# An attention and mixture kernel on one core: the first tile's weight splitting, scores and w_out x phi products in another order

**Profile.** One profiled execution on the slowest core, in us unless ns is written; L12 is line 12 of the kernel. 1 busy time (PEld: TensorE's weight loads), 2 busy tenths in 40 slices (PEclk: granted clock), 3 DMA queues, 4 the chain that ended last, 5 costly groups with the idle time before them and its releaser, 6 DMA issues.

```text
span 529.7 us, 15871 instructions
## 1 busy us (share of the span) xinstructions
PE 508.4 (96%) x6604; PEld 385.3 (73%) x6604; DVE 444.1 (84%) x824; ACT 401.4 (76%) x775; POOL 0.2 (0%) x4
## 2 busy tenths in 40 slices
PE   8889999999999999999999999999999999999982
PEld 7657777877787787778777877877787777645452
DVE  5797989999999999999999999999999999652143
ACT  1868979888988988898889889888988898612032
POOL 0000000000000000000000000000000000000000
PEclk9999999999999999999999999999999999999997
DMA  8982374244113121312231231223131226999997
GB/s 343 421 316 64 130 257 157 77 173 165 56 62 101 48 96 61 103 43 86 76 86 58 62 101 62 83 61 103 42 100 63 82 82 264 412 409 409 408 410 312
DMA packets 23399, 85.31 MB, mean 161 GB/s; under 512 B 2592, under 2 KB 2720, under 8 KB 21408
## 3 DMA queue, kind: packets, MB, share of 16 engines
q1 hardware_dynamic: 23184, 84.09, 43.5%
q10 hardware_dynamic: 144, 0.20, 0.1%
HBM read 77.99 MB, written 6.29 MB: 159 GB/s over the span
## 4 chain that ended last, share of the span: by engine, by line
PE 87%; DMA 4%; DVE 3%; ACT 2%; issue 2%; SPq 1%; DVEq 0%
PE hb L409 17%; PE hb L411 16%; PE hb L410 16%; PE gb L339 9%; PE sl L456 4%; PE at L339 4%; PE mb L433 4%; PE at L362 3%; PE at L386 3%; DMA place<-w 2%; DMA g<-w_in 2%; PE at L598 1%; PE hb L598 1%; PE mb L441 1%; PE sl L345 1%
## 5 line engine op out<-in xcount | busy, mean ns | idle before, releaser
L409 PE MATMUL hb<-w_hi,x_hi 128*128 128x512 f32 x384 | 162.5, 423 | 0.0
L411 PE MATMUL hb<-w_hi,x_lo 128*128 128x512 f32 x384 | 151.9, 396 | 0.0
L410 PE MATMUL hb<-w_lo,x_hi 128*128 128x512 f32 x384 | 151.3, 394 | 0.0
L715 ACT ACTIVATE hs<-hb 128x512 f32<-128x512 f32 x96 | 57.3, 597 | 49.4 <-PE hb L411 48.1
L411 PEld LDWEIGHTS hb<-w_hi,x_lo 128*128 128x128 f32 x384 | 72.2, 188 | 17.8
L409 PEld LDWEIGHTS hb<-w_hi,x_hi 128*128 128x128 f32 x384 | 72.2, 188 | 14.2 <-issue 0.2
L410 PEld LDWEIGHTS hb<-w_lo,x_hi 128*128 128x128 f32 x384 | 72.5, 189 | 12.0
L928 DVE SCALAR_TENSOR_TENSOR qq<-h,few,ab 128x512 f32<-128x512 f32 x96 | 71.7, 747 | 10.8 <-ACT h L717 10.7
L933 DVE SCALAR_TENSOR_TENSOR tt<-tt,cst,hs 128x512 f32<-128x512 f32 x96 | 72.1, 751 | 3.4
L722 ACT ACTIVATE qq<-qq,few 128x512 f32<-128x512 f32 x96 | 70.2, 731 | 5.7 <-DVE qq L928 4.3
L943 DVE SCALAR_TENSOR_TENSOR g<-tt,cst,qq 128x512 f32<-128x512 f32 x96 | 71.3, 746 | 2.5 <-ACT qq L726 0.5
(11 more groups left out here) (154 smaller groups left out, 543.0 us busy)
## 6 DMA issues: line engine op xcount, KB each, us to landing
place<-w SPq DMA_DIRECT2D x60, 512.0 KB, 10.2
v_in<-v_windows SPq DMA_DIRECT2D x24, 520.0 KB, 3.8
kw<-k_windows SPq DMA_DIRECT2D x24, 512.0 KB, 4.6
qT<-q_t SPq DMA_DIRECT2D x24, 256.0 KB, 2.7
wout<-w_out_t SPq DMA_DIRECT2D x4, 1024.0 KB, 14.3
wout<-w_out SPq DMA_DIRECT2D x4, 1024.0 KB, 6.6
g<-w_in SPq DMA_DIRECT2D x3, 1024.0 KB, 9.2
out_dram<-o_c SPq DMA_DIRECT2D x6, 512.0 KB, 5.6
```

The source lines that it names most:

```text
L409: mm(o, x_hi[:, p, xs], w_hi[:, f, kd, :], start=kd == 0, stop=False)
L410: mm(o, x_hi[:, p, xs], w_lo[:, f, kd, :], start=False, stop=False)
L411: i = mm(o, x_lo[:, p, xs], w_hi[:, f, kd, :], start=False, stop=kd == KD - 1)
```

**Timings so far.**

| | before |
|---|---|
| median of 3 runs | 532.05 us |
| profiled execution | 531.5 us, span 529.7 us |
| TensorE matmul busy | 508.4 us (96%) |
| VectorE busy | 444.1 us (84%) |
| ScalarE busy | 401.4 us (76%) |

**Computes.**

```python
# attention per head: 32 queries see 16 keys to the left, 8 to the right and 8 memory keys
scores = scale * q_c @ k_full.T;  a = softmax(scores);  x = a @ v_full      # x: 3072 x 512
h = x @ w_in                                                                # 512 x 2048
P = a[0] + a[1] * h + a[2] * h**2 + a[3] * h**3
Q = 1.0 + abs(b[0]) * abs(h) + abs(b[1]) * h**2
g = P / (Q + 1e-6);  y = g @ w_out                                          # 2048 x 512
logits = y @ phi                                                            # 3072 x 32
d = softmax(logits, over tokens);  slot_input = d.T @ y                     # 32 slots, 4 for each of 8 experts
slot_out[e] = relu(slot_input[e] @ w1[e]) @ w2[e]
out = softmax(logits, over slots) @ slot_out
```

**Change tried.** The load of the third w_in block is issued before q and k of tile 1. ScalarE writes w_hi of blocks 1 to 3 in two halves, and VectorE writes every w_lo in two halves. ScalarE's block 1 now stands before x_hi of tile 0, and the first half of VectorE's block 1 before x_lo of tile 0. On TensorE the scores of tile 1 move from before the first hidden block of tile 0 to behind it, with three more spin matmuls instead; the first two w_out x phi products of tile 0 move from behind its last hidden block to the middle of it, before the transposes of tile 1. On ScalarE the copy of Wp in step 2 moves ahead of the ln and exp of tile 1's last block. The semaphore counts follow.

```diff
@@ -276,8 +276,8 @@
             load_w_in(0)
             load_v(0)
             load_w_in(1)
+            load_w_in(2)
             load_qk(1)
-            load_w_in(2)
             load_w_in(3)
             load_v(1)
             for kd in range(KD):
@@ -397,7 +397,7 @@
             def hidden(b, t, f, kds=range(KD)):
                 n, p = b * T + t, t % 2
                 if isinstance(n, int) and n == 0:
-                    pe.wait_ge(w_lo_done, f + 1)
+                    pe.wait_ge(w_lo_done, 2 * f + 2)
                 if f == 0 and kds[0] == 0:
                     pe.wait_ge(x_hi_done, n + 1)
                     pe.wait_ge(x_lo_done, n + 1)
@@ -489,6 +489,8 @@
                 here, nxt, prev, prev2, nxt2 = (tile(o) for o in (0, 1, -1, -2, 2))
                 if here:
                     hidden(*here, 0)
+                if first:
+                    scores(*nxt)
                 if second:
                     wp_product(2)
                 if n == 2:
@@ -525,15 +527,15 @@
                     spin_drain(b, t, 1)
                 if here:
                     hidden(*here, 3, range(0, KD // 2))
+                if first:
+                    wp_product(0)
+                    wp_product(1)
                 if nxt:
                     x_transposes(*nxt)
                 if prev and not drain:
                     g_transposes(*prev, 3)
                 if here:
                     hidden(*here, 3, range(KD // 2, KD))
-                if first:
-                    wp_product(0)
-                    wp_product(1)
                 if second:
                     wp_turns()
                 if drain:
@@ -555,8 +557,7 @@
             attend(0, 0)
             spin(5, sl, acc)
             x_transposes(0, 0)
-            scores(0, 1)
-            spin(3, sl, acc)
+            spin(6, sl, acc)
             for t in range(T):
                 step(0, t)
             for b in range(1, B - 1):
@@ -777,11 +778,11 @@
                 here, nxt, prev, prev2 = (tile(o) for o in (0, 1, -1, -2))
                 if drain:
                     part_copy(*prev2)
+                if known and n == 2:
+                    wp_copy()
                 if prev:
                     inverse(FC * n - 1, 1)
                     inverse2(FC * n - 1, 1)
-                if known and n == 2:
-                    wp_copy()
                 if prev2 and 2 < n < N:
                     part_copy(*prev2)
                 if here:
@@ -829,12 +830,14 @@
 
             def w_high(f):
                 act.wait_ge(win_ready[f], 16)
-                A(w_hi[:, f, :, :], w_raw[f], ACT.Copy).then_inc(w_hi_done, 1)
+                for half in range(2):
+                    ks = slice(2 * half, 2 * half + 2)
+                    A(w_hi[:, f, ks, :], w_raw[f][:, ks, :], ACT.Copy).then_inc(w_hi_done, 1)
 
             softmax_exp(0, 0)
             pT_copy(0, 0)
+            w_high(1)
             x_high(0, 0)
-            w_high(1)
             w_high(2)
             act.wait_ge(const_ready, 16)
             act.wait_ge(consts_done, 6)
@@ -1021,12 +1024,15 @@
                 dve.wait_ge(win_ready[f], 16)
                 V.tensor_copy(w_hi[:, f, :, :], w_raw[f]).then_inc(w_hi_first, 1)
 
-            def w_low(f):
-                if f == 0:
-                    dve.wait_ge(w_hi_first, 1)
-                else:
-                    dve.wait_ge(w_hi_done, f)
-                V.tensor_tensor(w_lo[:, f, :, :], w_raw[f], w_hi[:, f, :, :].bitcast(f32), ALU.subtract).then_inc(w_lo_done, 1)
+            def w_low(f, halves=(0, 1)):
+                for half in halves:
+                    ks = slice(2 * half, 2 * half + 2)
+                    if f == 0:
+                        dve.wait_ge(w_hi_first, 1)
+                    else:
+                        dve.wait_ge(w_hi_done, 2 * f - 1 + half)
+                    V.tensor_tensor(w_lo[:, f, ks, :], w_raw[f][:, ks, :], w_hi[:, f, ks, :].bitcast(f32), ALU.subtract
+                                    ).then_inc(w_lo_done, 1)
 
             V.memset(nm[:, :], -NEG).then_inc(consts_done, 1)
             V.memset(acc[:, :], 0.0).then_inc(consts_done, 1)
@@ -1040,8 +1046,9 @@
             w_high(0)
             w_low(0)
             o_norm(0, 0)
+            w_low(1, (0,))
             x_low(0, 0)
-            w_low(1)
+            w_low(1, (1,))
             w_low(2)
             dve.wait_ge(consts_done, 6)
             for t in range(T):
```

**Predicted.** The prediction took TensorE to bound the kernel, busy without a gap from 76 to 430 us. Its terms, 1.1 + 1.9 + 0.6 = 3.6 us, gave 528.5 us, between 527.1 and 530.4.

**Outcome.** Run time went down by 0.58%.

| | before | after |
|---|---|---|
| median | 531.75 us (5 runs, the 3 above among them) | 528.73 us (5 runs, 527.4 to 529.32) |
| ratio | | 0.9942, 95% interval 0.9929 to 0.9954 |
| profiled execution | 531.5 us, span 529.7 us | 529.32 us, span 527.4 us |
| TensorE matmul busy | 508.4 us | 509.8 us |

The change makes the kernel 3.0 us faster. The page after, in the same views as before: the 40 slices (13.2 us each) and the engines of the chain that ended last.

The account below looks back on a forecast made before the run.

Parts of the forecast that it names:

- That it reaches the end: TensorE, busy without a gap from 76 to 430 us, passes tiles 0 to 2's savings on; last-stage weight loads move along.
- The copy of Wp: At tile 2, the copy moved ahead of the ln and exp lets TensorE go on about 0.6 us sooner.
- The products: Two w_out x phi products, 1.92 us, put into the 1.85 us wait before tile 1's transposes, vanish almost wholly: 1.9 us.
- first term: Tile 1's attention comes 1.1 us sooner, at 26.4 instead of 27.55 us.
- The sooner chain: Tile 1's softmax starts some 2.2 us sooner, ScalarE takes half back, so its attention comes 1.1 us sooner.
- the forecast 2.2: Tile 1's softmax, at 21.46 us before, starts some 2.2 us sooner, after its scores end at about 19.2.
- The sooner load: Third w_in block loaded before tile 1's q and k, plus w_in work in idle time: its remainder done by about 19.
- The rival, later q and k of tile 1: Landing 3 us later than the first hidden block needs, they stall TensorE before the second: about 533 us; slower, chance 0.03.

**Why the prediction was right.**

The forecast was 528.5 us, a gain of 3.6 us made up of 1.1 for a sooner start of tile 1's chain, 1.9 for the two w_out x phi products and 0.6 for the copy of Wp. Measured were 528.73 us and a gain of 3.0.

**The main cause.** TensorE has no slack from tile 1 to the last tile, and the change takes waits of TensorE out of the first tiles: its last hidden block starts 2.9 us sooner, and the time fell by 3.0 us (531.75 to 528.73). The larger part is the move of the two w_out x phi products (1.92 us of matmuls) into the wait before tile 1's transposes: alone it made the kernel 1.5 us faster (interval 0.7 to 2.2), and undone alone it moved tile 1's first hidden block from 34.45 to 35.80, 1.35 us, and the time from 528.73 to 529.77. The copy of Wp ahead of the ln and exp took away a wait of 0.57 us. The rest, about a microsecond, is VectorE reaching the softmax of tile 1 sooner (20.43 instead of 21.46 us) and passing 0.94 us of that on. Together they are 1.35 + 0.6 + 0.94 = 2.9 us, what the logits of tile 0 show.

**That it reaches the end: right.** The forecast was that TensorE, busy without a gap from 76 to 430 us, passes on what it saves, and that the weight loads of the last stage move with it. The 2.89 us at the logits of tile 0 were still 2.9 at the last hidden block, and the last stage's weight loads were issued from 416.88 us on instead of 419.78, 2.9 sooner. The last ones before the output landed 2.5 sooner, and in the profiled pair the end came 2.3 sooner (span 529.7 to 527.4).

**The copy of Wp, forecast 0.6 us: right.** With the copy put back the wait of 0.57 us before the logits returned, and the way there from tile 1's first hidden block grew from 21.49 to 22.12 us.

**The products, forecast 1.9 us: right in mechanism, too large.** The forecast took the wait as it stood in the kernel before, 1.85 us. But its own first term made VectorE earlier, and that shortens the same wait: with the rest of the change in place and the products left behind the hidden block, the wait was 1.26 us. The products last 1.92, so they overfill it and hold the transposes back by some 0.5 us. Undoing the move costs 1.35 us, not 1.9. Two terms that end at one wait can't both be taken in full.

**The sooner chain, forecast 1.1 us at tile 1's attention: nearly the size, by another path, and so in part luck.** The attention came only 0.38 us sooner (27.55 to 27.17). The forecast let ScalarE's part of the last w_in block take back half of what the softmax gained; it took all of it, and the exp of tile 1 started at 23.09 us instead of 22.90. But the attention is not what tile 1's transposes wait for. VectorE works from the softmax on without a gap and comes to the normalising of tile 1's x at 29.72 us (30.66 before), when the attention has been done since 28.03. So VectorE's own order carries the gain: the last step of that normalising starts at 30.15 instead of 31.09, 0.94 us sooner.

**Why the softmax gained 1.03 us and not the forecast 2.2.** The forecast started tile 0's first hidden block at about 15.5 us; it started at 16.49. Block 1's data landed only at 13.13 us, ScalarE's two halves took 2.00 us, and x_hi, which stands behind them now, slid from 14.19 to 15.04. The scores of tile 1, which stand behind that hidden block, ended at 20.32 instead of the forecast 19.2, and VectorE, done with the third block's remainder at 19.75 and not by 19, waited 0.68 us for them. With ScalarE's and VectorE's work on block 1 behind x again the first hidden block started at 15.43, as forecast. Yet the kernel took 528.27 us, no measurable gain: VectorE now reached the softmax only at 20.09, and TensorE ran ahead and waited 1.08 us for k of tile 2, which landed at 33.3 us when issued at 20.72 and at 33.7 when issued at 19.66. So the loss is covered by a second limit, just as late.

**The sooner load as the reason for the earlier softmax: less than half of it.** The forecast named the sooner load of the third block and work in idle time, and left the halves out. With that load alone put back the kernel took 528.46 us and the softmax moved by 0.46 us of the 1.03, and with the scores put back as well it took 528.86 us: in time neither can be told from the whole change. What helps without them is the split in halves: with the load at its old place VectorE starts its part of the block 1.09 us after ScalarE instead of 1.95. No run had the halves alone, or all but the halves, so their size is read from the traces and not from a time.

**The rival, later q and k of tile 1: the delay came, the wait didn't.** The forecast's way to a slower kernel was that q and k of tile 1, behind 1 MB more, hold up TensorE before the second hidden block. k landed at 17.6 us instead of 14.8, but with the scores behind the first hidden block it was wanted at 19.46, and TensorE reached them without a wait. In the old place the scores are the ones in danger: in two executions with k landing at about 15.0 TensorE waited 1.32 and 1.50 us, and its clock fell to half for some 3 us. How often that meets the kernel before isn't known, so it may have a part in the 3.0 us between the medians; in its one trace the clock stayed at 1.00 there, and the 2.9 us at the last hidden block hold without it.

**What to carry to other kernels.**

Where one engine is busy without a gap through the long middle of a kernel, each microsecond of its waits in the ramp-up is very nearly a microsecond of the total (here 2.9 us at the last hidden block, 2.3 of the profiled span and 3.0 of the median), and independent work placed in such a wait pays what is left of the wait, not the work's own length. When a change both shortens a wait and fills it, size the filling by the wait that the shortening leaves. Follow each wait to the engine that ends it: tile 1's transposes hung on VectorE's own order, not on the attention just before them. Before a chain is made still earlier, look for the next load that it will meet: here a transfer behind 4 MB in its queue landed at 33.05 to 33.7 us whether it was issued at 16.15 or at 20.72.

**What the runs showed of the hardware.**

TensorE's clock can fall after a short wait in the ramp-up. After waits of 1.32 and 1.50 us for k, from 13.6 or 13.8 to 15.1 us, the granted clock was 0.50, the level of 1.2 GHz, in 17 to 19 us in one execution and 16 to 18 in the other. The Trainium skill, "TensorE: Matmul & The Clock Gate", section "What's actually happening", says that a monitor gates the array's clock by how busy it has been recently, down to 1.2 GHz; the level agrees. But waits before the first hidden block of 1.06, 1.49 and 1.75 us, about a microsecond later and behind 12 spin matmuls, left it at 1.00 in four executions, and so did the kernel before's wait of 0.73 us before the same scores. The length of the wait alone doesn't decide it, and what does stays open.
